# Attention's weighted sum with a query half in each column group of TensorE, and x products of 144 columns

## What was changed

The column groups are given to the two halves of the queries (three tiles each) in place of the even and odd key blocks. Each key block now has eight products of 96 columns, four row groups by two halves, so 192 products a head in place of 96. Each half's sum is complete in its own 64 partitions; the copy to SBUF is 128x384 in place of 128x768. `to_x` becomes block diagonal, 144 columns wide, and a head has three x products of 144 columns in place of six of 72. The readers of the x products take the tiles in the new order. `bit_proj`, used at the start alone, shares the place of `weighted_t`.

```diff
-        bit_proj = att(P)
-        to_x = att(H, DE)
+        to_x = att(H, 2 * DE)
...
-        weighted_t = att(S)
+        weighted_t = att(S // 2)
+        bit_proj = weighted_t[:, 0:P]
...
-        QT = T * Q
-        sums_ps = quad_ps.rearrange("p (a n) -> p a n", a=P // Q)[:, :, 0:QT].rearrange("p a (t j) -> p a t j", t=T)
+        QT = TH * Q
+        sums_ps = quad_ps.rearrange("p (a n) -> p a n", a=P // Q)[:, :, 0:QT].rearrange("p a (t j) -> p a t j", t=TH)
...
-                nc.scalar.activation(weighted_t.rearrange("p (t a j) -> p a t j", t=T, j=Q), sums_ps, ACT.Copy).then_inc(s_turned, 1)
+                nc.scalar.activation(weighted_t.rearrange("p (t a j) -> p a t j", t=TH, j=Q), sums_ps, ACT.Copy).then_inc(s_turned, 1)
...
-                return bank[:, 0:T * DE].rearrange("p (t e) -> p t e", e=DE)[:, :, a:b]
+                return bank[:, 0:T * DE].rearrange("p (t s e) -> p s t e", s=2, e=DE)[:, :, :, a:b]
...
-                nc.vector.tensor_tensor(x_nat[:, :, p * D:(p + 1) * D], over_rows(bank, 0, D), inv_of(p, D), ALU.mult).then_inc(s_x_free, 1)
+                nc.vector.tensor_tensor(by_half(x_nat[:, :, p * D:(p + 1) * D]), over_rows(bank, 0, D), inv_of(p, D), ALU.mult).then_inc(s_x_free, 1)
...
-                for t in range(T):
-                    last = nc.tensor.matmul(bank[:, t * DE:(t + 1) * DE], weighted_t[:, t * P:(t + 1) * P], rhs, start=True, stop=True)
+                for t in range(TH):
+                    last = nc.tensor.matmul(bank[:, 2 * t * DE:2 * (t + 1) * DE], weighted_t[:, t * P:(t + 1) * P], rhs, start=True, stop=True)
...
                 for b in range(b0, b0 + n):
-                    for a in range(P // Q):
-                        rows = slice(Q * a, Q * (a + 1))
-                        side = slice(D * (b % 2), D * (b % 2 + 1))
-                        done = nc.tensor.matmul(quad_ps[side, 512 * a:512 * a + QT],
-                                                v_quarters[p][rows, b % 4, D * (b // 4):D * (b // 4 + 1)],
-                                                probs_t[p][rows, :, Q * b:Q * (b + 1)], start=(b < 2), stop=(b >= KB - 2))
+                    for half in range(2):
+                        side = slice(D * half, D * (half + 1))
+                        tiles = slice(TH * half, TH * (half + 1))
+                        for a in range(P // Q):
+                            rows = slice(Q * a, Q * (a + 1))
+                            done = nc.tensor.matmul(quad_ps[side, 512 * a:512 * a + QT],
+                                                    v_quarters[p][rows, b % 4, D * (b // 4):D * (b // 4 + 1)],
+                                                    probs_t[p][rows, tiles, Q * b:Q * (b + 1)], start=(b == 0), stop=(b == KB - 1))
```

More of the change, by code:

```diff
@@ L125, in att_sb @@
                     return attention.enter_context(nc.sbuf_tensor(name, shape, dt))
-                att_area = att_sb("att_area", [P, 12320], f32)
+                att_area = att_sb("att_area", [P, 12384], f32)
                 q_parts = [att_sb(f"q_parts{i}", [P, S]) for i in range(2)]
@@ L417, in _ @@
             for r0 in (0, D):
-                sp.dma_start(to_x[r0:r0 + D, :, D:DE], w_gate.rearrange("(h d) e -> d h e", d=D)).then_inc(s_wg, 16)
+                sp.dma_start(to_x[r0:r0 + D, :, r0 // D * DE + D:r0 // D * DE + DE], w_gate.rearrange("(h d) e -> d h e", d=D)).then_inc(s_wg, 16)
             cross(1, k_drained(1))
@@ L601, in _ @@
             for t in range(T):
-                col = t * DE
+                col = (t % TH * 2 + t // TH) * DE
                 x_half = nc.scalar.activation(x_nat[:, t, 0:D], work_banks[0][:, col:col + D], ACT.Copy, scale=row_inv[:, t:t + 1])
@@ L715, in more_constants @@
                     rows = slice(r0, r0 + D)
-                    step(nc.gpsimd.tensor_copy(to_x[rows, :, 0:D], ident[rows, rows].unsqueeze(1).broadcast_to([D, H, D])))
+                    side = r0 // D * DE
+                    other = DE - side
+                    step(nc.gpsimd.tensor_copy(to_x[rows, :, side:side + D], ident[rows, rows].unsqueeze(1).broadcast_to([D, H, D])))
+                    step(nc.gpsimd.memset(to_x[rows, :, other:other + DE], 0.0))
                 step(nc.gpsimd.memset(assigned[:, :, :], 0.0))
@@ L862, in over_rows, with by_half @@
             def over_rows(bank, a, b):
-                return bank[:, 0:T * DE].rearrange("p (t e) -> p t e", e=DE)[:, :, a:b]
+                return bank[:, 0:T * DE].rearrange("p (t s e) -> p s t e", s=2, e=DE)[:, :, :, a:b]
+            def by_half(rows):
+                return rows.rearrange("p (s t) e -> p s t e", s=2)
             def inv_of(p, n):
-                return row_inv[:, p * T:(p + 1) * T].unsqueeze(2).broadcast_to([P, T, n])
+                return row_inv[:, p * T:(p + 1) * T].rearrange("p (s t) -> p s t", s=2).unsqueeze(3).broadcast_to([P, 2, TH, n])
             def logits_of(p, bank):
-                nc.vector.tensor_tensor(head_logits, over_rows(bank, D, DE),
+                nc.vector.tensor_tensor(by_half(head_logits), over_rows(bank, D, DE),
                                         inv_of(p, E), ALU.mult).then_inc(s_head_logits, 1)
             def x_of(p, bank):
-                nc.vector.tensor_tensor(x_nat[:, :, p * D:(p + 1) * D], over_rows(bank, 0, D), inv_of(p, D), ALU.mult).then_inc(s_x_free, 1)
+                nc.vector.tensor_tensor(by_half(x_nat[:, :, p * D:(p + 1) * D]), over_rows(bank, 0, D), inv_of(p, D), ALU.mult).then_inc(s_x_free, 1)
             def max_tile(n, c):
```

## The program it belongs to

```python
mask = q_bucket[:, :, :, None] == k_bucket[:, :, None, :]
scores = scale * np.matmul(q, k.transpose(0, 1, 3, 2))
scores = np.where(mask, scores, -1000000000.0)
scores = scores - np.max(scores, axis=-1, keepdims=True)
attn = np.exp(scores)
attn = attn / (np.sum(attn, axis=-1, keepdims=True) + 1e-09)
return np.matmul(attn, v).astype(np.float32)
...
logits = x @ w_gate        # x: the heads' outputs, [1536, 512]
```

## Where the time went without the edit

| | |
|---|---|
| time, median of 3 | 773.66 us |
| profiled execution, span | 773.0 us |
| attention ends at about | 254 us |
| PE busy, whole span | 746.3 us (97%) |
| one head in the loop, 122.35 to 136.65 us | 14.30 us |
| in it: PE / PEld / DVE / ACT / POOL busy | 13.94 / 11.21 / 11.84 / 10.79 / 5.95 us |
| granted TensorE clock in it | 1.00 |
| PE's waits for DVE's maximum (L884), 46 to 232 us | 5.7 us in 15 waits |

### One profiled run, no edit

One profiled execution on the slowest core, in us unless ns is written; L12 is line 12 of the kernel. 1 busy time (PEld: TensorE's weight loads), 2 busy tenths in 40 slices (PEclk: granted clock), 3 DMA queues, 4 the chain that ended last, 5 costly groups with the idle time before them and its releaser, 6 DMA issues.

```text
span 773.0 us, 19384 instructions
## 1 busy us (share of the span) xinstructions
PE 746.3 (97%) x7797; PEld 629.6 (81%) x7797; DVE 481.2 (62%) x1097; ACT 269.0 (35%) x552; POOL 155.2 (20%) x192
## 2 busy tenths in 40 slices
PE   8999999999999899999999999999999999999996
PEld 5677877777777579999999999988887888878885
DVE  4878888888889798797797740753234323252321
ACT  4778777677664122222222212311103110211111
POOL 4533644644643011011011000000002000010002
PEclk9999999999999999999999999999999999999999
DMA  7255465465442064373363377400001000010001
GB/s 149 49 129 143 90 157 129 95 151 137 92 113 80 22 206 156 124 240 126 126 229 131 134 267 285 157 1 0 1 1 54 0 0 0 0 54 0 0 0 54
DMA packets 59106, 75.07 MB, mean 97 GB/s; under 512 B 28752, under 2 KB 43088, under 8 KB 58160
## 3 DMA queue, kind: packets, MB, share of 16 engines
q1 hardware_dynamic: 56560, 67.15, 30.3%
q0 software_dynamic: 2208, 7.21, 2.9%
q10 hardware_dynamic: 288, 0.01, 0.0%
HBM read 64.92 MB, written 6.29 MB: 92 GB/s over the span
## 4 chain that ended last, share of the span: by engine, by line
PE 91%; DVE 4%; issue 3%; ACT 1%; POOL 1%; DVEq 0%; ACTq 0%; POOLq 0%
PE quad_ps L1552 17%; PE quad_ps L1452 11%; PE quad_ps L1440 11%; PE quad_ps L1263 10%; PE score_ps L1535 8%; PE quad_ps L1535 8%; PE score_ps L1248 5%; PE score_ps L1249 4%; PE work_ps L1377 3%; PE work_ps L1234 3%; PE quad_ps L1272 2%; PE pv_ps L1216 1%; PE pv_ps L1222 1%; PE work_ps L1216 1%; PE pv_ps L1408 1%
## 5 line engine op out<-in xcount | busy, mean ns | idle before, releaser
L1552 PE MATMUL quad_ps<-y_s,w_in_s 128*128 128x512 f32 x576 | 137.8, 390 | 2.7 <-DVE y_s L1166 2.0
L1552 PEld LDWEIGHTS quad_ps<-y_s,w_in_s 128*128 128x128 f32 x576 | 107.9, 188 | 26.2 <-DVE y_s L1166 2.8
L1184 DVE TENSOR_TENSOR gate<-quad_ps,sig 128x512 f32<-128x512 f32 x48 | 33.2, 691 | 146.0 <-ACT sig L671 146.0
L884 DVE TENSOR_SCALAR_CACHE_REDUCE att_area<-score_ps 128x768 f32<-128x768 f32 x96 | 91.8, 957 | 36.8 <-PE score_ps L1249 35.3
L539 ACT ACTIVATE att_area<-att_area 128x768 f32<-128x768 f32 x96 | 90.2, 939 | 43.4 <-DVE att_area L884 42.3
L671 ACT ACTIVATE sig<-quad_ps 128x512 f32<-128x512 f32 x48 | 28.7, 598 | 210.6 <-PE quad_ps L1552 210.6
L1440 PE MATMUL quad_ps<-area,experts_w 128*128 128x192 f32 x512 | 96.1, 335 | 2.0 <-ACT area L631 1.6
L1452 PE MATMUL quad_ps<-area,experts_w 128*128 128x192 f32 x512 | 87.2, 328 | 0.0
L1440 PEld LDWEIGHTS quad_ps<-area,experts_w 128*128 128x128 f32 x512 | 81.8, 190 | 2.8 <-ACT area L631 2.8
L1452 PEld LDWEIGHTS quad_ps<-area,experts_w 128*128 128x128 f32 x512 | 82.9, 190 | 0.0
L1248 PE MATMUL score_ps<-k_parts,q_parts 128*128 128x512 f32 x192 | 72.0, 375 | 7.3 <-DVE att_area L884 7.3
(11 more groups left out here) (207 smaller groups left out, 1110.7 us busy)
## 6 DMA issues: line engine op xcount, KB each, us to landing
experts_w<-in_moe_w SPq DMA_DIRECT2D x15, 2048.0 KB, 8.6
att_area<-in_v SPq DMA_DIRECT2D x64, 192.0 KB, 3.8
experts_w<-in_moe_w_in SPq DMA_DIRECT2D x8, 512.0 KB, 5.5
w_out_raw<-in_moe_w_out SPq DMA_DIRECT2D x4, 1024.0 KB, 8.2
experts_w<-in_k SPq DMA_DIRECT2D x16, 192.0 KB, 3.6
experts_w<-in_q SPq DMA_DIRECT2D x16, 192.0 KB, 3.7
k_bits<-k_parts SPq DMA_DIRECT2D x16, 192.0 KB, 4.7
x_rows<-att_area SPq DMA_DIRECT2D x8, 384.0 KB, 3.1
```

The source lines that it names most:

```text
L884: nc.vector.tensor_scalar(probs[c % 3], score_ps[0][:, 0:S], 0.5 * BIG, None, ALU.min, ALU.min, accum_out=neg_max[:, c:c + 1]).then_inc(s_ ...
L1184: nc.vector.tensor_tensor(gate[:, :], layer_ps[f % 2][:, 0:GT], sig[:, :], ALU.mult).then_inc(s_mul, 1)
L1552: done = nc.tensor.matmul(layer_ps[f % 2][:, 0:GT], w_in_s[:, a, w_cols], y_s[:, c, b, :], start=(c == 0 and a + b == 0), stop=(c == DC - ...
```

## On the chip

The kernel now needs 10.4% more time.

The changed kernel takes 852.9 us (median of 4 runs, 851.52 to 857.83) against 773.73 us: 1.104 times as long, 95% interval 1.1018 to 1.1063. That is 79 us more, where I had forecast 3 us less.

The account below looks back on a forecast made before the run. TensorE's order of work was taken to set the time, held back only by VectorE's maximum. From 773.7 us, -1.4 in the loop and -0.3, -0.65, -0.6 at attention's end, sum -3.0, gave 770.7; 8 in 10 within 768.5 to 793.

Parts of the forecast that it names:

- the sum stays at about 3.9 us a head, if TensorE can start that many: Weighted sum in the attention loop: twice the products with half the columns each, so no change from about 3.9 us a head.
- The one rival with a price, a fixed time for each product: Weighted sum: at 27 ns a product, 192 need 5.2 us, +1.3 us a head, about 791 us; slower had 0.41.
- The price of a record: Weighted sum: a record of 96 columns costs about 10.2 ns, against 20.3 ns for one of 192.
- the shorter x products would be worth almost nothing in the loop: Attention loop: next scores wait for VectorE's maximum, so a head gains about 0.1 us, not 0.6; 14 heads, -1.4 us.
- the end of attention would gain: End of attention, nothing hidden: copy -0.3 us, last x products -0.65, those of the head before -0.6.

## Review

### Why the prediction was wrong

**The main cause, which the forecast lacked: TensorE's code.** The change doubles the weighted sum's products from 96 to 192 a head, and each is four instructions. The loop body grew from about 1,037 to about 1,781 instructions. The old body stays at the engine: no code moved from 100 to 200 us. The new one is fetched again in every iteration: 22 packets of 16 KB in the same stretch. TensorE waited 52 us for code in attention, 3.3 us on average at each jump back and up to 2.7 us between products; the old kernel had no such wait there. Kernels with the same products in the same order and only the code laid out otherwise show that it is this: the old kernel with two pairs of heads in an iteration lost 12 us, 8.9 of them in waits at its two jumps; the changed one with its loop written out, so without jumps, gained 33. Kernels with fewer key blocks show a cliff: with 22 of 24, about 1,653 instructions, no code moves in the loop and the kernel takes 786.5 us, with all 24 it takes 852.9; from 20 to 22 it was 1 us.

The trace agrees in kind with the Trainium skill's page "Runtime: NRT & Kernel Launch", section "Instruction fetch mechanics", which gives TensorE room for 2,048 instructions, refilled in blocks of 256, and says that a taken branch out of the current window forces a fetch. Here a body stayed at 1,653 and did not at 1,781, short of 2,048; but the section's window is of two pages, and bodies of 1,037 to 1,653 instructions, all over four blocks, jumped back without a wait of this kind, so for TensorE the measurement decides. The same section calls the cost of a block's border "mostly hidden". That holds at the old kernel's rate (written out, 777.2 us against 774.9), and not at the new one's: in the last head, 256 instructions ran in 1.81 us and the next began 3.75 us after the first.

**The step that failed** was "the sum stays at about 3.9 us a head, if TensorE can start that many". The forecast counted the columns to be streamed, 96 products of 192 against 192 of 96, and set aside what it takes to get twice as many products to the engine. TensorE could not start that many: the condition hid nearly all of the 79 us. Fetching code, the largest part, is in none of its terms and none of its rivals. The one rival with a price, a fixed time for each product, gave 791 us: the right side, but not the cause, and too little.

**The price of a record (one product is two) was mis-sized as well.** I took 10.2 ns for one of 96 columns, half of 20.3. With no fetch in the way it takes 13.3 ns, and 48 columns take 11.6. A product is two records, so it takes 26.6 ns: near the 27 ns of the rival. That is luck in part: the 27 ns were read from bf16 products of 8 columns with 128 columns of weights, of one record each. The Trainium skill's page "TensorE: Matmul & The Clock Gate", section "Back-to-back issue gap", states a floor of about 25 ns from start to start for small matmuls. Here records of 48 columns in eight tiles followed each other in 11.6 ns, so by record the floor does not hold in this packing. For the whole sum of a head: the old one takes 3 x 0.84 + 2.14 = 4.66 us from start to next start, not 3.9, since each of its four runs has a beginning that the forecast left out; the new one takes 3 x 0.97 + 2.62 = 5.53. That is 0.87 us more. The kernel with the change on every other head, where the code stayed, puts the net cost at 0.7 to 1.0 us for each changed head.

**The account.** By the starts of the x products in the two profiles, the first comes 1.9 us later than before. The twelve heads behind it take 240.4 us in place of 173.5, 66.9 more. The straight code from there to the last x products takes 9.7 us more: 78.5 us in all, of the 78.9 between the two spans. In the twelve heads TensorE waits 43.4 us for code, where it did not wait before, and is busy 21.6 us longer; the waits for the maximum grow by 1.6. The products' own cost, without fetches, is 8 to 12 us of it. What is left, some 11 to 15 us, is an estimate of what the lower clock after the waits costs (granted 0.93 over these heads, 1.00 before). The last head's sum took 10.7 us, 5.0 of it waiting for code, in place of 5.8; the 5.8 was read at a granted clock of 0.71, and the old kernel written out took 4.2 us for it at 1.00.

**What was right.** That the shorter x products would be worth almost nothing in the loop: I forecast 0.1 us a head, because the next scores wait for the maximum anyway; with that part alone changed a head still took 14.3 us. That the end of attention would gain: forecast about 1.25 us for the x products, and with them alone changed they took 1.1 us less there (that kernel was 2 us faster in all, 0.5 to 2.5 by its interval). That TensorE's order of work sets the time in the loop: it is why nearly every stall came through in full.

### What to carry to other kernels

Before you split a matrix product into smaller ones inside a loop, count the engine's instructions in the body, not only the columns: a product in plain f32 was four here, and the body stopped staying between about 1,650 and 1,780. In straight code count the time that 256 of them take; where it fell toward the 3.5 to 3.8 us that a block took to come, TensorE waited for its code. And look at the instruction queue over a steady stretch of the loop: if it shows packets, the body doesn't stay.

### What the runs showed of the hardware that was not expected

- One block of 256 instructions in straight code every 3.75 us in the last head of the changed kernel, with the DMA otherwise idle, and every 3.46 us in the last head of it written out; why they differ is open. The packet begins some 2.1 to 2.6 us before the block's first product runs.
- A jump back to code that is gone costs 3.3 us on average in the changed kernel and 4.8 us at the longest in the old one with two pairs in an iteration.
- Eight tiles of 32x64: 20.3, 13.3 and 11.6 ns a record with 192, 96 and 48 columns. From 96 to 48 columns only 1.7 ns is gained.
- Some 40% of the data traffic away (105 to 64 GB/s) took 7 us of 26 off the waits for code.
- A wait for code can cost clock as well: in the 7 to 8 us behind the five jumps of the changed kernel the granted clock was 0.82, 0.92, 0.50, 0.59 and 0.61, the 0.92 behind the shortest of the five waits (2.9 us), the 0.50 behind the longest (3.7 us).
